# Opening units on other banks, another order of the first products, and a second place for the activation's part

**Profiler page.** The page is one execution under the profiler, slowest core; times in us unless marked ns, Lnnn a source line. Parts: engine busy times, 40 slices in busy tenths (PEclk is TensorE's granted clock), DMA queues, the critical chain, the costliest instruction groups (busy, mean ns, idle before and its releaser), DMA issues.

```text
span 1621.4 us, 26553 instructions
## 1 busy us (share of the span) xinstructions
PE 1580.7 (97%) x10512; PEld 1484.4 (92%) x10512; DVE 993.8 (61%) x1371; ACT 622.0 (38%) x947; POOL 316.6 (20%) x434
## 2 busy tenths in 40 slices
PE   5998999999999999999999999999999999999999
PEld 4998999999999999999999988988988988988987
DVE  6896767868776775776674652662662562562642
ACT  4566434534543453453453331331241241241221
POOL 5563456756664200000000000000000000000000
PEclk9999999999999999999999999999999999999999
DMA  7485797789779647656736845744844844843741
GB/s 273 192 321 203 264 357 268 247 303 345 270 275 376 239 144 265 229 181 217 268 120 206 292 151 189 304 153 171 305 151 169 322 156 149 324 176 131 298 177 70
DMA packets 72938, 375.04 MB, mean 231 GB/s; under 512 B 9072, under 2 KB 13168, under 8 KB 38256
## 3 DMA queue, kind: packets, MB, share of 16 engines
q1 hardware_dynamic: 63216, 341.87, 58.2%
q0 software_dynamic: 9600, 31.46, 5.3%
HBM read 308.29 MB, written 65.01 MB: 230 GB/s over the span
## 4 chain that ended last, share of the span: by engine, by line
PE 88%; DVE 5%; issue 2%; DMA 2%; ACT 1%; POOL 1%; SPq 0%; ACTq 0%; DVEq 0%
PE banks L561 14%; PE banks L563 14%; PE banks L562 14%; PE banks L590 7%; PE banks L592 6%; PE banks L591 6%; PE banks L624 5%; PE banks L625 5%; PE banks L623 5%; PE a_bank L623 3%; PE a_bank L624 3%; PE a_bank L625 3%; DVE go_lo L1063 1%; PE a_bank L497 1%; DMA qkv<-in_chunks 1%
## 5 line engine op out<-in xcount | busy, mean ns | idle before, releaser
L561 PE MATMUL banks<-xo_hi,ring 128*128 128x384 f32 x1344 | 451.4, 336 | 7.6 <-issue 4.7
L563 PE MATMUL banks<-xo_hi,ring 128*128 128x384 f32 x1344 | 450.2, 335 | 0.0
L562 PE MATMUL banks<-xo_lo,ring 128*128 128x384 f32 x1344 | 450.1, 335 | 0.0
L1063 DVE TENSOR_TENSOR go_lo<-g_full,go_hi 128x768 fp32r<-128x768 f32 x288 | 287.4, 1002 | 248.4 <-ACT go_hi L811 247.7
L811 ACT CAST go_hi<-g_full 128x768 fp32r<-128x768 f32 x288 | 239.7, 837 | 369.3 <-PE banks L625 223.5
L590 PE MATMUL banks<-go_hi,ring 128*128 128x384 f32 x768 | 265.9, 346 | 7.9 <-ACT stage L785 3.9
L561 PEld LDWEIGHTS banks<-xo_hi,ring 128*128 128x128 f32 x1344 | 253.0, 188 | 11.9 <-issue 9.4
L592 PE MATMUL banks<-go_hi,ring 128*128 128x384 f32 x768 | 257.7, 336 | 0.0
L591 PE MATMUL banks<-go_lo,ring 128*128 128x384 f32 x768 | 257.5, 335 | 0.0
L562 PEld LDWEIGHTS banks<-xo_lo,ring 128*128 128x128 f32 x1344 | 253.1, 188 | 0.4
L563 PEld LDWEIGHTS banks<-xo_hi,ring 128*128 128x128 f32 x1344 | 253.0, 188 | 0.0
(11 more groups left out here) (130 smaller groups left out, 1919.4 us busy)
## 6 DMA issues: line engine op xcount, KB each, us to landing
ring<-w_split SPq DMA_DIRECT2D x242, 1024.0 KB, 5.4
qkv<-in_chunks SPq DMA_DIRECT2D x60, 384.0 KB, 4.6
w_split<-ring SPq DMA_DIRECT2D x22, 1024.0 KB, 4.8
w_split<-made_first POOLq DMA_DIRECT2D x44, 256.0 KB, 5.8
w_split<-sums POOLq DMA_DIRECT2D x44, 256.0 KB, 5.7
y_between<-stage SPq DMA_DIRECT2D x12, 768.0 KB, 7.3
x_raw<-y_between SPq DMA_DIRECT2D x6, 1536.0 KB, 10.0
out<-x_raw SPq DMA_DIRECT2D x36, 256.0 KB, 6.6
```

Source lines behind the costliest of these rows:

```text
L561: nc.tensor.matmul(h, hi, xo_hi[:, o, k, :], start=fresh and k == 0, stop=False, skip_group_check=not fresh)
L562: nc.tensor.matmul(h, hi, xo_lo[:, o, k, :], start=False, stop=False, skip_group_check=not fresh)
L563: last = nc.tensor.matmul(h, lo, xo_hi[:, o, k, :], start=False, stop=k == 1, skip_group_check=not fresh)
L1063: nc.vector.tensor_tensor(go_lo[:, slot, :, :], g_of(n), go_hi[:, slot, :, :], ALU.subtract).then_inc(glo_ready, 1)
```

**Old kernel.**

| what | value |
|---|---|
| median of 3 runs | 1620.06 us (1619.83 to 1620.67) |
| the profiled execution's own time, its span | 1623.24 us, 1621.4 us |
| PE busy | 1580.7 us (97%) |
| DVE, ACT, POOL busy | 993.8, 622.0, 316.6 us |
| PE busy in 0 to 40 us, in 40 to 80 us | 21.73, 38.04 us |
| PE busy in 120 to 200 us | 74.59 of 80 us |
| PE busy in 270 to 540 us, in 540 to 810 us | 264.50, 267.47 of 270 us |

**Computes.**

```python
# q, k, v: (8, 8, 576, 64); chunks of 64 tokens
scores = scale * (q_c @ k_c.T);  scores -= max(scores);  attn = exp(scores) / (sum + 1e-9)
x = (attn @ v_c)                         # as (4608, 512)
h = x @ w_in1                            # (4608, 2048)
g = maximum(h, 0) + alpha * minimum(h, 0)
x = g @ w_out1                           # (4608, 512)
h = x @ w_in2;  g = h - tanh(h);  out = g @ w_out2
```

**Patch.** It does the following:

- In the opening the six units use other banks of PSUM, scores wait for other copies, the steps of TensorE, ScalarE and VectorE are put in another order, the load of alpha is issued second, and the loads of units 2 and 3 go ahead of the raw weights 0 and 1. The operation on alpha stands behind the first shift on VectorE.
- In layer 0 the second product of pair 0 is done between the products 6 and 7 of that pair, and its block moves accordingly.
- `part` has two places, used in turn by pair, so ScalarE waits for an activation two pairs back instead of one; pairs 0 and 1 wait each for one half of the stored y.
- In run 5 the seven operand splits for run 6 and their sums stand one or two second-phase units further apart.
- In run 0 VectorE's sums of weights are done in two parts, and the loads of units 2 to 5 for the next run are issued two blocks earlier.

```diff
@@ -69,7 +69,7 @@
     if i == 3:
         return base(p + 1) + 4 if p < PAIRS - 1 else 56 + layer
     if p == 0:
-        return {1: 0, 2: 2, 5: 3, 6: 4, 7: 5}[i] if layer == 0 else {1: 0, 5: 1, 6: 2, 2: 3, 7: 4}[i]
+        return {1: 0, 5: 2, 6: 3, 2: 4, 7: 5}[i] if layer == 0 else {1: 0, 5: 1, 6: 2, 2: 3, 7: 4}[i]
     if p == 1 and layer == 0 and i in (1, 6):
         return 1 if i == 1 else base(1) + 1
     return base(p) + {6: 0, 1: 1, 5: 3, 2: 5, 7: 6}[i]
@@ -149,7 +149,7 @@
 
         stage = sb("stage", [P, 8 * HALF])
         y_stage = stage[:, 0:8 * HALF].rearrange("x (h t k n) -> x h t k n", h=2, t=2, k=2)
-        part = stage[:, 0:4 * HALF].rearrange("x (c n) -> x c n", c=4)
+        part = stage[:, 0:8 * HALF].rearrange("x (s c n) -> x s c n", s=2, c=4)
         s1, u2, u3 = sb("s1", [P, 2, HALF]), sb("u2", [P, 2, HALF]), sb("u3", [P, HALF])
 
         x_raw = sb("x_raw", [P, 2, 2, 2, HALF])
@@ -271,7 +271,7 @@
         def banks_of(u):
 
             if opening(u):
-                pair = u if u < 4 else (0, 2)[u - 4]
+                pair = (0, 2, 1, 3, 0, 2)[u]
                 return banks[:, 2 * pair - 2:2 * pair, :] if pair else a_bank
             return {1: banks[:, 4:6, :], 4: banks[:, 0:2, :]}.get(u % UPS, a_bank)
 
@@ -456,7 +456,7 @@
                 if opening(u):
                     pe.wait_ge(qkv_first_in[u], UNIT * 16)
                     if u >= 4:
-                        pe.wait_ge(x_copied, (1, 3)[u - 4])
+                        pe.wait_ge(x_copied, u - 3)
                 else:
                     s = u // UPS - 1
                     pe.wait_ge(qkv_in[u % 2], (u // 2 - UPS // 2 + 1) * UNIT * 16)
@@ -641,9 +641,9 @@
                 if layer_of(s) == 0:
                     product(s, 1, 0)
                     product(s, 1, 1)
-                    product(s, 2, 0)
                     product(s, 5, 0)
                     product(s, 6, 0)
+                    product(s, 2, 0)
                     product(s, 7, 0)
                     product(s, 6, 1)
                 else:
@@ -689,8 +689,8 @@
             scores(1)
             scores(2)
             transpose_attn(0)
+            output(0)
             scores(3)
-            output(0)
             transpose_attn(1)
             output(1)
             transpose_attn(2)
@@ -700,8 +700,8 @@
             transpose_attn(3)
             output(3)
             transpose_attn(4)
+            transpose_attn(5)
             output(4)
-            transpose_attn(5)
             output(5)
             for s in range(RUNS):
                 phase_a(s)
@@ -775,29 +775,29 @@
                 h = banks[:, bank_at(p, 0), 0:HALF]
                 act.wait_ge(block_done, done(s, product_at(layer_of(s), 2, p)))
                 if s and p == 0:
-                    if s <= SUPER:
-                        act.wait_ge(y_stored[0], 16 * s)
                     act.wait_ge(glo_ready, go_count(s, 0) - 1)
+                if 0 < s <= SUPER and p < 2:
+                    act.wait_ge(y_stored[p], 16 * s)
                 if layer_of(s) == 0:
-                    if after_pairs(s, p) > 1:
-                        act.wait_ge(g_ready, g_count(s, p, 0) - 2)
+                    if after_pairs(s, p) > 2:
+                        act.wait_ge(g_ready, g_count(s, p, 0) - 4)
                     nc.scalar.copy(g_full[:, p, 0, :], h)
-                    nc.scalar.activation(part[:, 0, :], h, ACT.Relu, scale=-1.0).then_inc(c11_read, 1)
-                else:
-                    act.wait_ge(c11_read, after_pairs(s, p) - 1)
+                    nc.scalar.activation(part[:, p % 2, 0, :], h, ACT.Relu, scale=-1.0).then_inc(c11_read, 1)
+                else:
+                    act.wait_ge(c11_read, after_pairs(s, p) - 2)
                     act.wait_ge(g_ready, g_count(SUPER - 1, PAIRS - 1, 1))
-                    nc.scalar.activation(part[:, 0, :], h, ACT.Tanh).then_inc(tanh11_ready, 1)
+                    nc.scalar.activation(part[:, p % 2, 0, :], h, ACT.Tanh).then_inc(tanh11_ready, 1)
 
             def act_rest(s, p):
 
                 h = g_full[:, p, 1:4, :]
                 act.wait_ge(c12_ready, after_pairs(s, p))
-                if after_pairs(s, p) > 1:
-                    act.wait_ge(g_ready, g_count(s, p, 0) - 1)
+                if after_pairs(s, p) > 2:
+                    act.wait_ge(g_ready, g_count(s, p - 2, 1) if p >= 2 else g_count(s - 1, PAIRS - 2 + p, 1))
                 if layer_of(s) == 0:
-                    nc.scalar.activation(part[:, 1:4, :], h, ACT.Relu, scale=-1.0).then_inc(part_ready, 1)
-                else:
-                    nc.scalar.activation(part[:, 1:4, :], h, ACT.Tanh).then_inc(part_ready, 1)
+                    nc.scalar.activation(part[:, p % 2, 1:4, :], h, ACT.Relu, scale=-1.0).then_inc(part_ready, 1)
+                else:
+                    nc.scalar.activation(part[:, p % 2, 1:4, :], h, ACT.Tanh).then_inc(part_ready, 1)
 
             def high_g(s, n):
                 f = unit_slice(n)
@@ -880,6 +880,11 @@
                         elif n == 29:
                             high_x(s + 1, B22)
                             high_x(s + 1, T4)
+                    elif s == SUPER - 1:
+                        if n in (1, 4):
+                            high_x(s + 1, B11 if n == 1 else B21)
+                        elif 0 <= n - 6 < OPERANDS - 2:
+                            high_x(s + 1, n - 4)
                     elif s < RUNS - 1 and 0 <= n - 1 < OPERANDS:
                         high_x(s + 1, n - 1)
                 if layer == 0:
@@ -891,31 +896,29 @@
 
             exponent(0)
             exponent(1)
-            high_parts(0, 0)
             place_attnT(0)
             exponent(2)
-            high_parts(0, 1)
             copy_x(0)
-            high_parts(0, 3)
+            high_parts(0, 0)
             place_attnT(1)
-            high_parts(0, 4)
+            high_parts(0, 2)
             copy_x(1)
-            high_parts(0, 5)
             exponent(3)
             place_attnT(2)
+            high_parts(0, 5)
+            copy_x(2)
             exponent(4)
-            copy_x(2)
+            exponent(5)
+            place_attnT(3)
             high_parts(0, 8)
+            copy_x(3)
             high_x(0, B11)
             high_x(0, B21)
-            exponent(5)
-            place_attnT(3)
-            copy_x(3)
+            place_attnT(4)
             high_parts(0, 11)
-            place_attnT(4)
+            place_attnT(5)
+            high_parts(0, 13)
             copy_x(4)
-            high_parts(0, 13)
-            place_attnT(5)
             copy_x(5)
             high_x(0, T1)
             copy_s1(0, 0)
@@ -988,11 +991,19 @@
             def bank(p, i):
                 return banks[:, bank_at(p, i), 0:HALF]
 
-            def weight_sums(p):
+            def weight_sums(p, part):
 
                 a11, a12 = raw_place(p)[:, 0, 0:256], raw_place(p)[:, 0, 256:512]
                 a21, a22 = raw_place(p)[:, 1, 0:256], raw_place(p)[:, 1, 256:512]
                 s2, s3, s4 = sum_of("S2", p), sum_of("S3", p), sum_of("S4", p)
+                if part == 1:
+                    dve.wait_ge(w_sum, 4 * p + 2)
+                    nc.vector.tensor_tensor(s2, a21, a11, ALU.subtract).then_inc(w_sum, 1)
+                    dve.wait_ge(w_sum, 4 * p + 3)
+                    if p >= 4:
+                        dve.wait_ge(wlo_ready, product_at(0, 3, p - 4) + 1)
+                    nc.vector.tensor_tensor(s4, a12, s2, ALU.subtract).then_inc(w_sum, 1)
+                    return
                 landed, count = raw_arrived(p)
                 dve.wait_ge(landed, count)
                 dve.wait_ge(w_sum, 4 * p)
@@ -1000,12 +1011,6 @@
                 nc.vector.tensor_tensor(s3, a11, a21, ALU.subtract).then_inc(w_sum, 1)
                 dve.wait_ge(w_sum, 4 * p + 1)
                 nc.vector.tensor_tensor(a21, a21, a22, ALU.add).then_inc(w_sum, 1)
-                dve.wait_ge(w_sum, 4 * p + 2)
-                nc.vector.tensor_tensor(s2, a21, a11, ALU.subtract).then_inc(w_sum, 1)
-                dve.wait_ge(w_sum, 4 * p + 3)
-                if p >= 4:
-                    dve.wait_ge(wlo_ready, product_at(0, 3, p - 4) + 1)
-                nc.vector.tensor_tensor(s4, a12, s2, ALU.subtract).then_inc(w_sum, 1)
 
             def sum_u2(s, p):
                 dve.wait_ge(s1_ready, after_pairs(s, p))
@@ -1042,7 +1047,7 @@
                     if p == 0:
                         dve.wait_ge(glo_ready, go_count(s, 0) - 1)
                     dve.wait_ge(tanh11_ready, after_pairs(s, p) - SUPER * PAIRS)
-                    nc.vector.tensor_tensor(g_full[:, p, 0, :], bank(p, 0), part[:, 0, :], ALU.subtract).then_inc(c11_read, 1)
+                    nc.vector.tensor_tensor(g_full[:, p, 0, :], bank(p, 0), part[:, p % 2, 0, :], ALU.subtract).then_inc(c11_read, 1)
 
             def activate(s, p):
                 dve.wait_ge(part_ready, after_pairs(s, p))
@@ -1051,10 +1056,10 @@
```

(31 more changed lines are left out.)

**Predicted.** TensorE was taken to bound the kernel, 1580.7 of 1621.4 us busy, so only idle time could be won. Terms 4 + 3.5 + 2 + 0.7 = 10.2 us off 1620.06 gave about 1610 us, between 1606.5 and 1615.

**Effect.** Change in run time: -1.1%.

| what | before | after |
|---|---|---|
| median, 4 runs of each | 1620.3 us | 1602.72 us (1600.93 to 1604.22) |
| ratio, 95% interval | | 0.9891 (0.9874 to 0.9908) |
| the profiled execution's span | 1621.4 us | 1602.4 us |
| PE busy in 120 to 200 us | 74.59 us | 78.96 us |
| PE busy in 540 to 810 us | 267.47 us | 270.00 us |

The change takes off 17.6 us; by the interval it is 14.9 to 20.4 us. That is outside the forecast range of 1606.5 to 1615 us: the direction was right and the size too small by a factor of 1.7.

The account below looks back on a forecast made before the run.

Parts of the forecast that it names:

- The unit load: First run's second phase: the sixth unit's load, issued two blocks earlier, should land in time; 4 us gained.
- The wait on the one part buffer: Copy and Relu of the last pair's first quarter: six waits of 3.9 us on L785; a second buffer gains 3.5 us.
- The new waits on the y stores: Waits added by the change: should cost nothing, since pair 1's turn comes some 20 us into a run.
- The second product behind the sixth: Opening: it fills the gap in which the u sum is made, gaining 0.8 us or a little more.
- The spread x operations: Sixth run only: they relieve VectorE, and of the 3.2 us on go_lo perhaps 0.7 us goes.
- The opening: Start of the kernel: the first product, at 37.67 us, should start about 1 us sooner.
- The forecast wait of 1.7 us of the sixth unit: Opening: scores of the sixth unit no longer wait 1.7 us for the third unit's copy.
- The way to the other side: Late raw weights delay GpSimd's low parts and the opening by 10 us or more; about 1624 us; slower 0.03.
- the forecast's 0.7 us for alpha: Opening: alpha's operation, 0.7 us, now stands in VectorE's early line.

Follow-up runs that it names:

- run 5: Not a follow-up: the kernel's own sixth run, in layer 0, counted from 0; nothing was changed to make it and it has no measured time of its own.
- run 3: Not a follow-up: the kernel's own fourth run, in layer 0, counted from 0; nothing was changed to make it and it has no measured time of its own.

**Why the prediction was right in its direction and wrong in its size.**

The kernel took 1602.72 us instead of 1620.3, 17.6 us less; the forecast was 1610, 10 us less. Its frame held: TensorE bounds the kernel, and idle time taken from it shortens the end one for one. The main cause of the outcome is that TensorE lost much more at these places than its wait rows say, and lost it at more places than were counted. From 38 us on its wait rows shrink by 11.1 us (from 30 waits to 12), yet the profiled execution ends 19.0 us earlier. As an estimate, 18 waits fewer at 0.26 us beside the row are 4.7 us, the clock that no longer falls is 1.7 us, and the first product started 2.3 us sooner in this trace: 19.8 us in all, within 1 us of the 19.0.

In what follows, the lead is how much sooner the same operation starts than in the trace of the kernel before, and a gain by trace is how much the lead grows at a place; a gain with a range in brackets comes from the ratio of the times on one chip. Point by point:

- **The unit load, forecast 4 us, gave 5.9.** The mechanism was right: issued two blocks earlier, the load lands in time. With only these loads moved the kernel took 1613.81 us, 8.1 us less (5.4 to 10.7), and its trace gains 5.9 us at this place. The term was the 4.1 us of the wait alone. It left out that the granted clock fell to 1.2 GHz after the wait: twelve passes took 3.75 us in place of 2.08, 1.7 us more. With the loads moved, neither the wait nor the fallen clock is there.
- **The wait on the one part buffer, forecast 3.5 us, gave 4.8.** The mechanism was right. With the second place alone the kernel took 1614.67 us, 7.3 us less (4.7 to 9.7), and its trace gains 4.8 us at the six places. Six waits had 3.9 us in their rows, but each costs about 0.26 us more: at one with a row of 0.52 us, two starts took 1.14 us in place of 0.35, so 0.79 us was lost. In run 0 a new wait of 0.84 us on the low part of g took most of the gain back there. The new waits on the y stores cost nothing, as forecast: none of TensorE's waits in the kernel after is behind them.
- **The second product behind the sixth, forecast about 1 us in run 0, gave 4 to 4.7.** This is the step that failed outright. The gap before product 7, while VectorE makes the sum that this product adds onto, stands in every run of layer 0, six times, as a row of 0.75 or 0.76 us put down to "issue", 4.5 us in all. The forecast passed these rows over and counted the gap once, by another row: the 0.77 us for L1024 in run 0 is the wait of product 4 for the next sum. With the order alone the kernel took 1616.92 us, 5.7 us less (4.1 to 7.3). By trace runs 4 and 5 gained 1.0 us each, run 3 0.7, and run 0 1.4 to 2.2. Runs 1 and 2 gained nothing, since there product 6, now one block earlier, has to wait instead. In the kernel after this happens in runs 1, 2 and 3, with 0.92, 0.82 and 0.62 us at 182.5, 321.9 and 462.3 us. There product 6 waits in the program for VectorE to have copied y out of its bank, and each of the three waits ends 0.1 us after such a copy (L1080), as here:

```profile
181.38 1.01 DVE L1080 COPY stage<-banks 128x384 f32<-128x384 f32 x2
182.50 0.41 PE L561 MATMUL banks<-xo_hi,ring 128*128 128x384 f32 x1 [0.92 <-issue]
```

- **The spread x operations, forecast 0.7 us, gave 2.4.** With them alone the kernel took 1618.39 us, 2.3 us less (0.5 to 4.0). All four waits on the low part of g in run 5 went, 1.5 us by their rows and about 1.0 us by the lost overlap. The forecast took half of the rows and none of the overlap.
- **The opening, forecast 1 us, gave nothing to be seen in the whole.** Without it, but with all the rest, the kernel took 1602.24 us, ratio 0.9881 (0.9864 to 0.9897), against 0.9891 (0.9874 to 0.9908) with it; by the third pair both traces stand at the same time. The forecast wait of 1.7 us of the sixth unit is gone, but others came: TensorE's waits before 38 us sum to 18.9 us in the kernel after and 18.3 us in the kernel before. The new opening starts the first product 1.7 us sooner there, but raw weights that land later keep GpSimd at work beside VectorE, whose x operations take 1.37 to 1.49 us in place of 0.95, and TensorE waits for them. On the kernel before it gave 1.9 us by itself (0.5 to 3.6), so a small gain that the other parts take up is not excluded. The 2.3 us by which the first product starts sooner in the trace after mislead: in the six traces with the old opening it started anywhere from 35.18 to 37.67 us.
- **The weight sums of run 0, done in two parts, were not priced.** Three waits for GpSimd's low parts between 60 and 100 us, 0.7 us by their rows, are gone; the lead grows by 1.3 us between the third and the last pair in both traces that have this part, and by at most 0.4 us in the five that don't. It wasn't run by itself, so this rests on the traces.
- **The way to the other side**, GpSimd's low parts made late by the raw weights, came in part and by another road: GpSimd's sums started at 13.23 us instead of 10.80, so that by the traces its later work met VectorE's x operations and made three of them 1.5 us longer; beyond the 0.75 us ahead of the first product, which both kernels have, TensorE waited for no low part, and the sixth unit's load came in time.

By traces the parts are 5.9 + 4.8 + 4 to 4.7 + 2.4 + 1.3 = 18.4 to 19.1 us, and the two profiled executions differ by 19.0. That the sums meet is in part luck: in the whole change the new order gains 0.1 us in run 3 and not 0.7, and 0.9 us of the 19.0 comes near 525 us, where a wait for weights of 0.65 us is missing, as it is in five other traces whose parts don't touch it. By times, the load, the second place, the order and the x operations alone give 8.1 + 7.3 + 5.7 + 2.3 = 23.4 us, against 17.6 us for the whole change, which has the opening and the weight sums besides. Each of the four has an interval 3 to 5 us wide, so the times show that each part gains, but neither its exact size nor whether the parts take something from each other.

**What to carry to other kernels.**

Price a wait by the starts of the instructions around it, not by its idle row, and count the same gap in every repetition of the loop, also where the row says "issue". A wait of several us on TensorE can be worth more than its length: after one of 4.12 us the granted clock fell to half, and twelve passes took 1.7 us more. A step that starts earlier may meet another engine's work and be slowed by it, so follow a lead to the next point that both kernels share before it is believed.

**What the runs showed that was not expected.**

- Each of the five profiled executions with a wait of 4.1 us or more near 160 us (4.12, 4.12, 5.65, 4.14 and 4.30 us) belongs to a kernel with the old load times; none of the three with the new ones has it. In the kernel before, the granted clock over 120 to 200 us was 0.98; with the loads moved it was 1.00. The clock also fell once, at about 109.7 us, behind two waits of 0.76 and 0.84 us, and not behind two of 0.82 and 0.85 us in another trace.
- VectorE and GpSimd slow each other: 128x768 operations of VectorE took 1.37 to 1.49 us beside GpSimd's and 0.95 us otherwise. Even the small operation on alpha (128x16) took 0.70 us at 34.86 us, with GpSimd at work, and 0.16 us at 7.97 us, with GpSimd idle, so the forecast's 0.7 us for alpha was four times too much. No run was made that changes this overlap alone.
- The kernel before ranged from 1617.79 to 1624.58 us in 19 runs on one chip and from 1619.83 to 1620.67 in four on another occasion. The six profiled executions with the old opening differ by 2.5 us in when the first product starts, so a difference of 1 us in it needs more runs than were made here. By the third pair, three traces with the old opening and the old order stood 1.4 to 3.3 us ahead of that of the kernel before, and the one with the new opening alone 2.9 us: one trace of each can't price this stretch.
